# Gate logits of each token tile computed with the gate weights stationary in four 32-column strips, and turned back

**Trace summary.** How to read it: one execution, slowest core, us unless ns; L and a number is a source line. 1 busy time by engine, 2 the same in 40 slices (tenths; PEclk the granted TensorE clock), 3 DMA queues, 4 the chain that set the end, 5 groups by cost and what they waited for, 6 DMA issues and landing times.

```text
span 570.8 us, 9148 instructions
## 1 busy us (share of the span) xinstructions
PE 542.7 (95%) x2950; PEld 437.5 (77%) x2951; DVE 393.4 (69%) x893; ACT 300.5 (53%) x594; POOL 67.2 (12%) x142
## 2 busy tenths in 40 slices
PE   4798999999999999999999999998999999999994
PEld 3577688865888888888877777786888888888883
DVE  6877767878211229611179999999778778887782
ACT  4676677774323339633276656555444445444441
POOL 5100100003433310000400000000300000300002
PEclk9899999999999999999999999999999999999998
DMA  9981422571440008100203323100100000100001
GB/s 195 190 187 46 99 58 70 194 280 48 178 154 19 19 21 315 32 18 18 92 2 110 100 85 98 50 1 1 75 0 1 0 1 0 73 0 0 0 0 75
DMA packets 57630, 41.47 MB, mean 73 GB/s; under 512 B 33408, under 2 KB 47744, under 8 KB 57600
## 3 DMA queue, kind: packets, MB, share of 16 engines
q1 hardware_dynamic: 52912, 34.23, 21.1%
q0 software_dynamic: 2464, 6.83, 3.6%
q10 hardware_dynamic: 2224, 0.04, 0.2%
HBM read 38.32 MB, written 6.30 MB: 78 GB/s over the span
## 4 chain that ended last, share of the span: by engine, by line
PE 71%; DVE 16%; ACT 6%; issue 3%; DMA 2%; POOL 1%; POOLq 0%; ACTq 0%; DVEq 0%; SPq 0%
PE bank L1023 15%; PE bank L1009 14%; PE bank L975 11%; PE bank L955 11%; PE bank L649 5%; DVE w_split_all L1716 3%; PE bank L732 2%; PE bank L700 2%; ACT act_l L1246 2%; DVE act_r L1703 2%; DVE g_split L1729 2%; DVE act_e L1697 2%; ACT act_l L1248 2%; PE bank L750 2%; PE bank L726 2%
## 5 line engine op out<-in xcount | busy, mean ns | idle before, releaser
L1023 PE MATMUL bank<-w_split_all,g_split 128*128 128x512 f32 x564 | 138.9, 396 | 2.1 <-ACT w_raw L1263 1.6
L1009 PE MATMUL bank<-yT,w_split_all 128*128 (+1 forms) x576 | 138.7, 390 | 0.8 <-DVE w_split_all L1716 0.8
L1023 PEld LDWEIGHTS bank<-w_split_all,g_split 128*128 128x128 f32 x564 | 105.6, 189 | 29.1 <-ACT g_split L1256 5.1
L1009 PEld LDWEIGHTS bank<-yT,w_split_all 128*128 128x128 f32 x576 | 108.2, 188 | 23.9 <-issue 1.2
L1657 DVE TENSOR_TENSOR hT_slot<-bank,hT_slot 128x512 fp32r<-128x512 f32 x24 | 16.5, 687 | 92.9 <-ACT hT_slot L1201 92.9
L1246 ACT ACTIVATE act_l<-act_e,twos 128x512 f32<-128x512 f32 x48 | 34.8, 725 | 73.2 <-DVE act_e L1697 73.2
L975 PE MATMUL bank<-e_split,hT_slot 128*128 128x512 f32 x288 | 68.5, 393 | 0.0
L955 PE MATMUL bank<-e_split,xT_slot 128*128 128x512 f32 x288 | 67.4, 390 | 0.0
L955 PEld LDWEIGHTS bank<-e_split,xT_slot 128*128 128x128 f32 x288 | 54.0, 188 | 11.2
L975 PEld LDWEIGHTS bank<-e_split,hT_slot 128*128 128x128 f32 x288 | 53.2, 188 | 10.5
L1240 ACT ACTIVATE act_e<-bank 128x512 f32<-128x512 f32 x48 | 28.6, 596 | 47.8 <-PE bank L1009 47.8
(11 more groups left out here) (253 smaller groups left out, 743.6 us busy)
## 6 DMA issues: line engine op xcount, KB each, us to landing
e_raw<-in_moe_w_dram SPq DMA_DIRECT2D x32, 512.0 KB
w_raw<-in_moe_w_in_dram SPq DMA_DIRECT2D x16, 256.0 KB, 2.7
w_raw<-in_moe_w_out_dram SPq DMA_DIRECT2D x16, 256.0 KB, 3.0
k_raw<-in_k_dram SPq DMA_DIRECT2D x6, 512.0 KB, 6.6
q_raw<-in_q_dram SPq DMA_DIRECT2D x12, 256.0 KB, 3.2
v_tile<-in_v_dram SPq DMA_DIRECT2D x12, 256.0 KB, 5.3
x_store<-x_tile SPq DMA_DIRECT2D x12, 256.0 KB, 3.4
v_side<-v_tile SPq DMA_DIRECT2D x8, 80.0 KB, 3.3
```

What stands on the lines that cost most here:

```text
L1009: last = pe.matmul(bank[:, HIDDEN_BANKS[f % 4], :], w_split(f)[:, wp, 0, c * P:(c + 1) * P], yT[:, yp, c, bass.ds(b * TB, TB)], start=(c = ...
L1023: last = pe.matmul(bank[:, OUT0 + t, :], g_split[:, f % 2, gp, t * P:(t + 1) * P], w_split(f)[:, wp, 1, :], start=(f == 0 and gp == 0 and ...
```

**Old kernel.**

| what | value |
|---|---|
| median of 3 runs (lowest, highest) | 572.66 us (570.16, 572.8) |
| the profiled execution's own time | 572.6 us |
| its span | 570.8 us |
| busy PE (TensorE) | 542.7 us, 95% |
| busy PEld (its weight loads) | 437.5 us, 77% |
| busy DVE (VectorE) | 393.4 us, 69% |
| busy ACT (ScalarE) | 300.5 us, 53% |
| busy POOL (GpSimd) | 67.2 us, 12% |
| attention steps 1 to 11, by the chain of waits | about 30 to 122 us from the start |

**Reference program.**

```python
# B, H, S, D = 2, 8, 768, 64; block 32, window 16; E = 8 experts; N = 1536 tokens
x = attention(q, k, v)                       # scores over a window of keys and block summaries
x = x.transpose(0, 2, 1, 3).reshape(N, 512)  # N x (H * D)
logits = x @ w_gate + modality_bias[modality_id]        # w_gate: 512 x 8
e_idx = argmax(logits, axis=1)
gate = softmax(logits)[arange(N), e_idx]
for e in range(E):                           # top-1 experts, 512 -> 1024 -> 512
    y[e_idx == e] = gate * (relu(x @ w1[e]) @ w2[e])
h = y @ w_in                                 # 512 -> 2048
out = (h * tanh(softplus(h))) @ w_out        # 2048 -> 512
```

**Change tried.** Before, the tile's `xT_tile` chunk is the stationary operand (128 x 128) and the 16 columns of gate weights move. After, the gate weights of a chunk, padded to 32 columns, are stationary and the 128 tokens move; each of the four chunks writes its own strip of 32 partitions of bank 0. VectorE copies the 128 x 128 result to `logitsT`, TensorE transposes it into bank 1 after the values have been weighed, and `keep_logits` reads it there, with an access pattern that skips the padding. The last tile (i = 11) keeps the direct form, with 32 columns in place of 16.

```diff
--- before.py
+++ after.py
@@ -34,7 +34,9 @@
 
 HIDDEN_BANKS = (5, 7, 6, 4)
 
-LOGIT_AT = (1, 400)
+LOGIT_AT = (1, 384)
+TURNED_AT = (0, 384)
+STRIP = 32
 
 
 def bass_block_summary_attention__top1_moe__mish_mlp_kernel(
@@ -207,7 +209,8 @@
         xT_first = sa("xT_first", [P, DC, P])
         hT_first = sa("hT_first", [P, FC, P])
         p_inv = sa("p_inv", [P, 2, H])
-        wg_pair = sa("wg_pair", [P, DC, 2, E])
+        wg_pair = sa("wg_pair", [P, DC, STRIP // E, E])
+        logitsT = sa("logitsT", [P, P])
         head_logits = sa("head_logits", [P, H, E])
         tile_logits = sa("tile_logits", [P, E])
         first.close()
@@ -256,7 +259,7 @@
             v0_loaded0 v0_loaded1 v0_loaded2 v0_loaded3 v0_loaded4 v0_loaded5 v1_loaded side_zeroed0 side_zeroed1 vside_loaded0 vside_loaded1 probs_padded vsum_psum vsum_copied vsum_copied_dve
             q_loaded qT_psum qT_copied scores_psum scores_made exp_made
             pT_main_psum pT_side_psum pT_main_copied pT_side_copied pv_psum inv_made x_made x_stored
-            x_psum xT_copied logits_psum logits_made dve_step gate_cleared gate_exp rank_psum
+            x_psum xT_copied logits_psum turned_psum turned_kept logits_made dve_step gate_cleared gate_exp rank_psum
             first_found first_ranked first_end_made first_chosen first_placed first_rows first_rows_psum first_rows_kept slots_found gates_made slots_psum pool_step rows_found rows_psum gates_found gates_psum gates_kept rows_kept routed runs_made table_made starts_made
             tokens_numbered rows_picked pool_seen tokens_scattered
             raw_loaded0 raw_loaded1 raw_loaded2 raw_loaded3 raw_loaded4 raw_loaded5 raw_loaded6 raw_loaded7
@@ -741,14 +744,29 @@
                     last = pe.transpose(bank[:, at, c * P:(c + 1) * P], xT_tile[:, c, :], ident[:, :])
                 last.then_inc(s["x_psum"], 1)
 
-            def logit(i):
+            def logits_by_strip(i):
 
                 if i == 0:
                     pe.wait_ge(s["wg_spread"], 3)
                 pe.wait_ge(s["xT_copied"], i + 1)
                 for c in range(DC):
-                    last = pe.matmul(bank[:, LB, LCOL + 2 * E * c:LCOL + 2 * E * (c + 1)], xT_tile[:, c, :],
-                                     wg_pair[:, c, :, :].rearrange("p two e -> p (two e)"), start=True, stop=True)
+                    strip = slice(c * STRIP, (c + 1) * STRIP)
+                    last = pe.matmul(bank[strip, TURNED_AT[0], TURNED_AT[1]:TURNED_AT[1] + P],
+                                     wg_pair[:, c, :, :].rearrange("p w e -> p (w e)"), xT_tile[:, c, :],
+                                     start=True, stop=True, tile_position=(0, c * STRIP))
+                last.then_inc(s["turned_psum"], 1)
+
+            def turn_logits(i):
+
+                pe.wait_ge(s["turned_kept"], i + 1)
+                pe.transpose(bank[:, LB, LCOL:LCOL + P], logitsT[:, :], ident[:, :]).then_inc(s["logits_psum"], 1)
+
+            def last_logits():
+
+                pe.wait_ge(s["xT_copied"], G)
+                for c in range(DC):
+                    last = pe.matmul(bank[:, LB, LCOL + c * STRIP:LCOL + (c + 1) * STRIP], xT_tile[:, c, :],
+                                     wg_pair[:, c, :, :].rearrange("p w e -> p (w e)"), start=True, stop=True)
                 last.then_inc(s["logits_psum"], 1)
 
             transpose_q(0)
@@ -839,7 +857,7 @@
                 if not is_first:
 
                     pe.wait_ge(s["scores_made"], 2 * i + 3 if more >= 1 else 2 * i + 1)
-                    logit(i - 1)
+                    logits_by_strip(i - 1)
                 if m is not None:
                     pe.wait_ge(s["qT_copied"], i + 3)
                     turn_keys(m, 1, TBK)
@@ -847,6 +865,8 @@
                     pe.wait_ge(s["x_made"], G - 1)
                     turn_first()
                 weigh_values(i, 1)
+                if not is_first:
+                    turn_logits(i - 1)
 
             tile_step(0, is_first=True)
             for i in range(1, KB + 1):
@@ -897,7 +917,7 @@
 
             first_hidden(0, 0)
             pe.wait_ge(s["logits_made"], G - 1)
-            logit(G - 1)
+            last_logits()
             first_hidden(0, 1)
             transpose_x(G - 1, G, PS)
             first_hidden(0, 2)
@@ -1348,13 +1368,20 @@
                 d.tensor_tensor(heads(x_tile[:, :]), heads(bank[:, at, :]),
                                 p_inv[:, i % 2, :].unsqueeze(2).broadcast_to([P, H, D]), ALU.mult).then_inc(s["x_made"], 1)
 
+            def keep_turned(i):
+                dve.wait_ge(s["turned_psum"], i + 1)
+                if i > 0:
+                    dve.wait_ge(s["logits_psum"], i)
+                d.tensor_copy(logitsT[:, :], bank[:, TURNED_AT[0], TURNED_AT[1]:TURNED_AT[1] + P]).then_inc(s["turned_kept"], 1)
+
             def keep_logits(i, scored):
                 dve.wait_ge(s["logits_psum"], i + 1)
                 dve.wait_ge(s["inv_made"], 4 * i + 4)
 
                 dve.wait_ge(s["scores_psum"], scored)
-                d.tensor_tensor(head_logits[:, :, :], bank[:, LOGIT_AT[0], LOGIT_AT[1]:LOGIT_AT[1] + H * E].rearrange("p (h e) -> p h e", e=E),
-                                p_inv[:, i % 2, :].unsqueeze(2).broadcast_to([P, H, E]), ALU.mult).then_inc(s["parts_summed"], 1)
+                strips = bank[:, LOGIT_AT[0], LOGIT_AT[1]:LOGIT_AT[1] + P].rearrange("p (c two e) -> p c two e", two=STRIP // E, e=E)
+                d.tensor_tensor(head_logits[:, :, :].rearrange("p (c two) e -> p c two e", two=2), strips[:, :, 0:2],
+                                p_inv[:, i % 2, :].rearrange("p (c two) -> p c two", two=2).unsqueeze(3).broadcast_to([P, DC, 2, E]), ALU.mult).then_inc(s["parts_summed"], 1)
                 dve.wait_ge(s["parts_summed"], 2 * i + 1)
                 d.tensor_reduce(tile_logits[:, :], head_logits[:, :, :].rearrange("p h e -> p e h"), AX.X, ALU.add).then_inc(s["parts_summed"], 1)
                 dve.wait_ge(s["parts_summed"], 2 * i + 2)
@@ -1471,6 +1498,7 @@
                 if more:
                     masked(i + 1, 1, t_next)
                 if not is_first:
+                    keep_turned(i - 1)
                     keep_logits(i - 1, 2 * i + 3 if more else 2 * i + 1)
                 if i == EARLY:
                     find_first()
```

**After the run.** New time over old: 1.014, so slower.

| | before | after |
|---|---|---|
| median (lowest to highest) | 571.5 us (570.16 to 572.8) | 579.69 us (577.61 to 580.52) |
| ratio, 95% interval | | 1.014 (1.0115 to 1.0166) |
| profiled execution, its span | 572.6 us, 570.8 us | 579.46 us, 577.7 us |

A forecast was written before the change was run, and what follows sets the result against it. TensorE was taken to set the pace, except in the three key steps, where VectorE's key copies and sums also lie on the chain. Sum: 572.7 + 4.5 + 0.8 = 578.0 us, range 574.0 to 581.5.

The forecast's parts named there:

- late key work, three steps: Attention steps with keys: keep_logits and VectorE's key copies start some 1.5 us later in each; +4.5 us in all.
- steps 4 to 7: Attention steps without keys: waiting for logits at the next tile's scores gives back most of 0.3 us; counted as zero.
- ranking the first tokens: Where VectorE finds and ranks first tokens, TensorE already waited 0.6 us for place_e; that work starts later: +0.8 us.
- step 9 to the experts: Late attention steps without keys: no term of their own, among the other steps that were counted as zero.
- The other side: Whole attention: unseen slack absorbs the delayed key work, all eleven tiles keep 0.3 us, giving 569.4 us; chance of faster 0.08.

**Why the forecast of a slower kernel was right, and what it left out.**

**The main cause: one instruction's place in TensorE's list holds up VectorE's list.** The transpose that turns the logits back was put behind the weighing of the values. VectorE's next instruction reads its result, and in the three steps with keys the copies and sums of keys come after it. In the first of them `head_logits`, the first of VectorE's logit instructions, began 1.88 us later, counted from the start of the transposes of q (39.21 - 35.84 = 3.37 us against 37.46 - 35.97 = 1.49). That delay went through the key copies and sums to `pT_side`, VectorE's copy of turned probabilities, for which TensorE then stood 2.04 us in place of 0.50. The three key steps grew by 7.7 us, nearly the whole of the loss. It is shown from both sides: a wait of this kind on VectorE in the old kernel, with no other change, made it 581.33 us against 571.0, and the new kernel with that one transpose moved ahead of the keys in the three key steps took 573.31 us against 579.69.

**The sum.** 578.0 us was forecast, 5.3 us over the 572.7 then known for the kernel before; 579.69 came out, 8.2 us over its 571.5. That the two times lie only 1.7 us apart is in part luck, as the forecast started 1.2 us too high. By term, in the profiled executions:

| term | forecast | measured |
|---|---|---|
| late key work, three steps | 3 x 1.5 = 4.5 us | 3 x 1.87 = 5.6 us |
| slower clock behind the new idle time | not seen | 2.1 us |
| steps 4 to 7 | 0 | -0.35 us in step 4, then -0.05 us each |
| ranking the first tokens | +0.8 us | +0.77 us |
| step 9 to the experts | 0 | +0.53 us |

**The mis-sized term** is the 1.5 us by which VectorE's key work was to start later in each key step. The forecast let all that follows the strips on TensorE, and with it the turn, begin 0.4 us earlier than before. But the second half of the keys goes into the bank from which ScalarE copies `qT`, the turned q, and waits for that copy: it began 1.33 us behind the start of the transposes of q in both kernels (37.30 - 35.97 and 37.17 - 35.84), with TensorE idle 0.32 us in the new one. The time saved was waited away, and the delay is about 1.5 + 0.4 us, measured 1.88 us.

**The missing term** is the clock, for which the forecast had nothing. After the first idle of 2.04 us TensorE's granted clock was 0.54 for the next 3.2 us, so mostly at its 1.2 GHz level, and four transposes took 0.85 us in place of 0.44. With 14 transposes added in the gap the clock stayed at 1.00, and two key steps became shorter by 1.31 and 0.81 us, though the key work was as late as without them. The Trainium skill, TensorE: Matmul & The Clock Gate, § HAM oscillation — how this bites in real kernels, tells of a kernel in which a wait for a DMA takes the clock down, so that the next burst of matmuls starts slow. The trace of the changed kernel agrees in part, with waits for VectorE: behind the first idle the clock was at 0.50 from 43.8 us on, 0.2 us after TensorE went on; behind the second it was 1.00 for 0.8 us more and 0.52 only from 57.3 us; behind the third, of equal length, it stayed at 1.00. Why these three differ stays open.

**The steady steps** (5 to 7) were counted as zero, since the wait for the logits at the next tile's scores was to give back what the strips save, and they came out so. The logits fell from 0.80 to 0.36 us, and the turn gave back 0.11. TensorE then stood at the scores: 0.87 us lay between the start of the probabilities' four transposes and the scores (92.98 - 92.11), against 0.66 before (93.16 - 92.50). The profile files these 0.21 us under issue (it shows nothing that TensorE waited for), but in the kernel the scores wait there for `logits_made`, which VectorE's last logit instruction gives, and that ended at 92.71 + 0.17 = 92.88 us:

```profile
92.71 0.17 DVE L1388 TENSOR_TENSOR logits<-tile_logits,bias 128x8 f32<-128x8 f32 x1
```

With the first scores 0.07 us longer, the step went from 7.24 to 7.19 us. The strips were as cheap as the 0.4 us estimated for them. The Trainium skill, TensorEngine Tiling (Array Packing), § Key Properties, states that different tiles of the array can load weights and multiply in parallel. The trace fits it: eight strip instructions took 0.36 us of the chain, 0.045 us each, and the four of the side values, with 128 x 128 weights and as many moving columns, 0.64 us, 0.16 us each. The strips' weight loads are shorter, too (108 ns in place of 192), and no run separates the two.

**The ranking of the first tokens** was forecast to begin later on VectorE, with TensorE waiting for it at the scores, and so it did: `place_e`, the last result that those scores need, began 112.01 - 104.79 = 7.22 us after the start of the step's logits in place of 104.16 - 97.71 = 6.45 us. In the next step TensorE also waited 0.7 us for `in_row`, VectorE's next work for the first tokens behind the late logits, for which it had not waited before; the forecast left this out.

**The other side**, the forecast's strongest case for a faster kernel, was that slack would absorb the delayed key work and that all eleven tiles would keep their 0.3 us. It failed on both parts: the key steps grew by 7.7 us in all, and a steady step kept 0.05 us.

**What to carry to other kernels.**

When an operation is split in two with another engine between the halves, look at what stands behind the waiting instruction in every in-order list, not only at the cost of the halves: here 0.44 us saved on TensorE cost 1.9 us in each key step, slow clock aside, because VectorE's key work queued behind the second half. Place the second half where its engine would be idle anyway; moved ahead of the keys, into a gap where TensorE waited for a copy, the change cost 0.3 us a key step. Before a saving is carried forward in a sum, find the next wait: if what follows is released by another engine, the saving ends there.

**What the runs showed of the hardware.**

Behind a TensorE idle of 2.04 us the granted clock fell in two of three cases in the changed kernel (0.54 over the 3.2 us behind the first) and in two of three in the old kernel with the added wait; in the changed kernel it cost 1.31 and 0.81 us on top of the idle itself. Transposes of the identity were enough to hold it: with 14 of them (1.75 us) and 0.36 us idle the clock was 1.00 in all three places. Four 32-column strips of a 128-column float32 product took 0.36 us in all, less than half of the 0.80 us that four products with 128 x 128 weights and 16 moving columns took.
